# Query and key halves turned as pairs of heads, one constant product fewer, and the weights' transfers in another order

### What does this kernel compute?

```python
def _attn_ref(q, k, v):              # B=2, H=8, S=768, D=64
    block, window = (32, 16)
    k_sum = k.reshape(B, H, nb, block, D).max(axis=3)
    v_sum = v.reshape(B, H, nb, block, D).mean(axis=3)
    scores_l = scale * np.matmul(q, k.transpose(0, 1, 3, 2))
    mask_l = np.abs(pos[:, None] - pos[None, :]) < window
    scores_s = scale * np.einsum('bhsd,bhnd->bhsn', q, k_sum) + np.log(block)
    scores_l_m = np.where(mask_l, scores_l, -1000000000.0)
    a = softmax(np.concatenate([scores_l_m, scores_s], axis=-1))   # sum + 1e-09
    return np.matmul(a, np.concatenate([v, v_sum], axis=2))
# x: (1536, 512), then two layers
def _moe_ref(x, w_gate, w_val, w_out):               # d_ff = 1536
    g = x @ w_gate
    return (g * (1.0 / (1.0 + np.exp(-g))) * (x @ w_val)) @ w_out
def _moe2_ref(x, w_in, w_out, a, b):                 # d_ff = 2048
    h = x @ w_in
    P = a[0] + a[1] * h + a[2] * h**2 + a[3] * h**3
    Q = 1.0 + np.abs(b[0]) * np.abs(h) + np.abs(b[1]) * h**2
    return (P / (Q + 1e-6)) @ w_out
```

### What was edited?

A half of a query or key tile is turned by four transposes of 128 columns instead of eight products of 64 output partitions. For the first four tiles (keys of the first batch entry, the first query tile) a half is then a pair of heads' columns of one head and both tokens, so each half needs copies of 64 partitions; for all later tiles the transfer lays the two tokens apart in the slot, in pieces of 256 bytes in place of 512, and one ScalarE copy of 128 partitions takes a half. The token means of the values are no longer summed in pairs on GpSimd: TensorE takes both tokens, in four products of 128 columns for each, into four partition groups of PSUM, and VectorE copies them in four pieces. The window mask and the logarithm of 32 are added by one constant product instead of two. The second parts of w_gate and w_val are issued in steps of attention, and w_out comes in three parts instead of two.

```diff
+        split_nat = [place.rearrange("p h r d -> p (h r d)").rearrange("p (r h d) -> p r h d", r=2, h=H)
+                     for place in nat]
...
-        def vs_bank(n):
-            return psum[:, bank_number(n), :]
+        def vs_part(n, j):
+            return psum[32 * j:32 * j + NS, bank_number(n), j * P:(j + 1) * P]
...
+        W1O_PARTS = [(0, 2), (2, 4), (4, FT1)]
...
-        WEIGHTS_BEHIND = [11, 14, 17]
+        WEIGHTS_BEHIND = [8, 11, 13, 16, 19]
...
+        def by_parity(kind, b, t):
+            return kind != "v" and (kind, NTILE * b + t) not in FIRST_TURNS
...
+        def queries(n, i, a):
+            return q_T[a * D:(a + 1) * D, n % 2, :, i:TILE:2]
...
+                if by_parity(kind, b, t):
+                    sp.dma_start(split_nat[m % NAT], rows.rearrange("h (p r) d -> p r h d", r=2)
+                                 ).then_inc(nat_in[m % NAT], 16)
+                else:
+                    sp.dma_start(nat[m % NAT].rearrange("p h r d -> p h (r d)"),
+                                 rows.rearrange("h (p r) d -> p h (r d)", r=2)).then_inc(nat_in[m % NAT], 16)
...
-                if n == 0:
-                    sp.dma_start(gv_raw[:, 0:KT, at], gate_cols[:, :, at]).then_inc(w1_in[0], 16)
-                elif n == 1:
-                    sp.dma_start(gv_raw[:, KT:2 * KT, at], val_cols[:, :, at]).then_inc(w1_in[0], 16)
-                else:
+                if n == 2:
                     sp.dma_start(coef[:, 0:4], coef_a.partition_broadcast(P)).then_inc(coef_in, 16)
                     sp.dma_start(coef[:, 4:6], coef_b.partition_broadcast(P)).then_inc(coef_in, 16)
+                elif n % 3 == 0:
+                    load_gate(n // 3)
+                else:
+                    load_val(n // 3)
...
-            load_part(1)
             sp.wait_ge(scores_ready, N_G)
-            sp.dma_start(w1o_slots[:, 0:2, :], out_rows[:, 0:2, :]).then_inc(w1o_in[0], 16)
-            sp.dma_start(w1o_slots[:, 2:FT1, :], out_rows[:, 2:FT1, :]).then_inc(w1o_in[1], 16)
+            for i, (lo, hi) in enumerate(W1O_PARTS):
+                sp.dma_start(w1o_slots[:, lo:hi, :], out_rows[:, lo:hi, :]).then_inc(w1o_in[i], 16)
             for i in range(2, W_PARTS):
-                load_part(i)
+                load_gate(i)
+                load_val(i)
...
-            def pair_values(b, t):
-                m = number["v", b, t]
-                slot = nat[m % NAT]
-                pool.wait_ge(nat_in[m % NAT], 16 * (m // NAT + 1))
-                nc.gpsimd.tensor_tensor(slot[:, :, 0, :], slot[:, :, 0, :], slot[:, :, 1, :],
-                                        ALU.add).then_inc(v_paired, 1)
...
# ScalarE, take_halves
-                    if kind == "v" or r == 1:
+                    if kind == "v":
                         continue
...
+                    if by_parity(kind, b, t):
+                        if kind == "k":
+                            nc.scalar.copy(kT[b % 2][:, :, t * TILE + r:(t + 1) * TILE:2], bank).then_inc(k_copied, 1)
+                            continue
                         n = NTILE * b + t
                         if n >= 2:
                             act.wait_ge(scores_ready, GT * (n - 1))
-                        nc.scalar.mul(q_T[:, n % 2, :, 0:TILE:2], bank, SCALE).then_inc(q_copied[0], 1)
+                        nc.scalar.mul(q_T[:, n % 2, :, r:TILE:2], bank, SCALE).then_inc(q_copied[0], 1)
+                    elif kind == "k":
+                        for i in range(2 if r == 0 else 1):
+                            nc.scalar.copy(kT[b % 2][r * D:(r + 1) * D, :, t * TILE + i:(t + 1) * TILE:2],
+                                           bank[i * D:(i + 1) * D]).then_inc(k_copied, 1)
+                    else:
+                        nc.scalar.mul(queries(t, 0, r), bank[0:D], SCALE).then_inc(q_copied[0], 1)
...
-            act.wait_ge(w1o_in[1], 16)
             for j in range(1, FT1 // 2):
+                if j < len(W1O_PARTS):
+                    act.wait_ge(w1o_in[j], 16)
...
# VectorE, copy_value_sums
-                nc.vector.tensor_copy(v_win[TK:KEYS, g % VS, :], vs_bank(bank_of["v", b, 0, 0])[TK:KEYS]
-                                      ).then_inc(vsum_copied, 1)
+                for j in range(HP):
+                    nc.vector.tensor_copy(v_win[TK:KEYS, g % VS, j * P:(j + 1) * P], vs_part(bank_of["v", b, 0, 0], j)
+                                          ).then_inc(vsum_copied, 1)
...
# TensorE, use_half
                 if kind == "v":
-                    if r == 0:
-                        pe.wait_ge(v_paired, NTILE * b + t + 1)
-                        mm(vs_bank(n)[TK:KEYS], avg[:, t, :], slot[:, :, 0, :], start=(t == 0),
-                           stop=(t == NTILE - 1)).then_inc(v_summed, 1)
+                    for j in range(HP):
+                        last = mm(vs_part(n, j), avg[:, t, :], slot[:, 2 * j:2 * j + 2, r, :], start=(t + r == 0),
+                                  stop=(t == NTILE - 1 and r == 1))
+                    last.then_inc(v_summed, 1)
                     return
                 for h in range(HP):
-                    for a in range(2):
-                        last = mm(qk_bank(n)[a * D:(a + 1) * D, h, :], slot[:, 2 * h + a, r, :], ident[:],
-                                  start=(h == 0), stop=(h == HP - 1))
+                    if by_parity(kind, b, t):
+                        columns = split_nat[m % NAT][:, r, 2 * h:2 * h + 2, :]
+                    else:
+                        columns = slot[:, 2 * h + r]
+                    last = tr(qk_bank(n)[:, h, :], columns.rearrange("p i d -> p (i d)"), ident[:])
                 last.then_inc(qk_ready, 1)
...
# TensorE, scores
-                mm(bank[:, :, 0:KEYS], ident_b[:], masks[:, kind, :].unsqueeze(1).to_broadcast([P, HP, KEYS]),
+                mm(bank[:, :, 0:KEYS], pick[:], masks[:, kind, :].unsqueeze(1).to_broadcast([P, HP, KEYS]),
                    start=True, stop=False)
-                mm(bank[:, :, TK:KEYS], ones_b[:], log_b[:], start=False, stop=False)
```

More of the change, by code:

```diff
@@ L131, in attention_and_two_layers @@
         ident = sb("ident", [P, P])
-        ident_b = sb("ident_b", [P, P], BF16)
-        ones_b = sb("ones_b", [P, P], BF16)
+        pick = sb("pick", [P, P], BF16)
         masks = sb("masks", [P, 3, KEYS], BF16)
-        log_b = sb("log_b", [P, HP, NS], BF16)
         avg = sb("avg", [P, NTILE, NS])
@@ L182, in attention_and_two_layers @@
         qk_ready = sem("qk_ready")
-        k_copied = [sem(f"k_copied{i}") for i in range(2)]
+        k_copied = sem("k_copied")
+        k_odd_copied = sem("k_odd_copied")
         k_summed = sem("k_summed")
         q_copied = [sem(f"q_copied{i}") for i in range(2)]
-        v_paired = sem("v_paired")
         v_summed = sem("v_summed")
@@ L200, in attention_and_two_layers @@
         w1_in = [sem(f"w1_in{i}") for i in range(W_PARTS)]
-        w1o_in = [sem(f"w1o_in{i}") for i in range(2)]
+        w1o_in = [sem(f"w1o_in{i}") for i in range(len(W1O_PARTS))]
         w2_in_s = sem("w2_in_s")
@@ L289, in nat_read, with keys_copied @@
             kind, b, t = tile = tiles[m]
-            return (v_summed, NTILE * b + t + 1) if kind == "v" else (qk_ready, turned[(*tile, 1)] + 1)
-        def half_copied(kind, b, t, r):
-            return ({"k": k_copied, "q": q_copied}[kind][r], NTILE * b + t + 1)
+            return (v_summed, NK * b + 2 * t + 2) if kind == "v" else (qk_ready, turned[(*tile, 1)] + 1)
+        def by_parity(kind, b, t):
+            return kind != "v" and (kind, NTILE * b + t) not in FIRST_TURNS
+        def keys_copied(b, t, r):
+            if b:
+                return [(k_copied, 3 * NTILE + NK * (b - 1) + 2 * t + r + 1)]
+            return [(k_copied, 3 * t + 2 + r)] + ([(k_odd_copied, t + 1)] if r else [])
+        def queries(n, i, a):
+            return q_T[a * D:(a + 1) * D, n % 2, :, i:TILE:2]
         bank_before = {n: max((i for i in range(n) if bank_number(i) == bank_number(n)), default=None)
@@ L309, in load_tile @@
                     sp.wait_ge(*nat_read(m - NAT))
[L310 to L313, removed]
+                rows = {"q": q, "k": k, "v": v}[kind][b, :, t * TILE:(t + 1) * TILE, :]
+                if by_parity(kind, b, t):
[4 more added lines that the diff above has]
+                                 rows.rearrange("h (p r) d -> p h (r d)", r=2)).then_inc(nat_in[m % NAT], 16)
             def load_values(g):
@@ L327, in _, with load_gate, load_val @@
             w1o_slots = w1o_raw.rearrange("p (m n) -> p m n", m=FT1)
-            def load_part(i):
+            def load_gate(i):
                 at = slice(i * FP, (i + 1) * FP)
                 sp.dma_start(gv_raw[:, 0:KT, at], gate_cols[:, :, at]).then_inc(w1_in[i], 16)
+            def load_val(i):
+                at = slice(i * FP, (i + 1) * FP)
                 sp.dma_start(gv_raw[:, KT:2 * KT, at], val_cols[:, :, at]).then_inc(w1_in[i], 16)
             def load_weights(n):
```

(97 more changed lines are left out.)

### What does the profiler show before the change?

One profiled execution on the slowest core, in us unless ns is written; L12 is line 12 of the kernel. 1 busy time (PEld: TensorE's weight loads), 2 busy tenths in 40 slices (PEclk: granted clock), 3 DMA queues, 4 the chain that ended last, 5 costly groups with the idle time before them and its releaser, 6 DMA issues.

```text
span 663.6 us, 10378 instructions
## 1 busy us (share of the span) xinstructions
PE 649.8 (98%) x3772; PEld 528.2 (80%) x3772; DVE 392.5 (59%) x601; ACT 345.9 (52%) x700; POOL 366.4 (55%) x305
## 2 busy tenths in 40 slices
PE   8999998999999999999999999999999999999997
PEld 5686776888888888888888887888888888888885
DVE  4577862222224222224222238999889888888885
ACT  2465572222223222223222238888787777887774
POOL 5436473344444444444444437777767777677763
PEclk9999999999999999999999999999999999999999
DMA  8867459500000000000000050000010000010001
GB/s 231 207 165 204 126 173 388 229 0 0 0 0 0 1 0 0 0 0 0 0 0 0 0 212 10 1 1 0 1 64 1 1 1 0 16 49 1 0 1 64
DMA packets 46950, 35.62 MB, mean 54 GB/s; under 512 B 19777, under 2 KB 38209, under 8 KB 46401
## 3 DMA queue, kind: packets, MB, share of 16 engines
q1 hardware_dynamic: 46912, 35.13, 17.0%
HBM read 31.98 MB, written 3.15 MB: 53 GB/s over the span
## 4 chain that ended last, share of the span: by engine, by line
PE 91%; DVE 4%; DMA 2%; ACT 1%; issue 1%; POOL 0%; SPq 0%; DVEq 0%; POOLq 0%; ACTq 0%
PE psum L1007 16%; PE psum L1009 16%; PE psum L1008 15%; PE psum L1083 6%; PE psum L1084 6%; PE psum L1085 6%; PE psum L980 5%; PE psum L982 5%; PE psum L981 5%; PE psum L925 3%; PE psum L947 3%; DMA raw<-in_moe_w_out 2%; PE psum L969 2%; PE psum L956 2%; PE psum L920 1%; PE psum L891 1%
## 5 line engine op out<-in xcount | busy, mean ns | idle before, releaser
L1007 PE MATMUL psum<-xh,w_in 128*128 128x512 f32 (+1 forms) x480 | 188.1, 392 | 3.9 <-POOL w_in L440 3.9
L1008 PE MATMUL psum<-xl,w_in 128*128 128x512 f32 (+1 forms) x480 | 187.3, 390 | 0.0
L1009 PE MATMUL psum<-xh,w_in 128*128 128x512 f32 (+1 forms) x480 | 187.3, 390 | 0.0
L440 POOL TENSOR_TENSOR w_o<-raw,w_o 128x512 fp32r<-128x512 f32 x84 | 108.5, 1292 | 116.6 <-ACT w_o L582 84.1
L789 DVE TENSOR_TENSOR arena<-psum,arena 128x512 f32<-128x512 f32 x36 | 24.9, 691 | 195.9 <-PE psum L1009 195.9
L440 POOL TENSOR_TENSOR w_in<-raw,w_in 128x1024 fp32r<-128x1024 f32 x36 | 86.2, 2394 | 77.1 <-ACT w_in L540 77.1
L1007 PEld LDWEIGHTS psum<-xh,w_in 128*128 128x128 f32 x480 | 90.5, 189 | 23.7 <-POOL w_in L440 3.9
L1009 PEld LDWEIGHTS psum<-xh,w_in 128*128 128x128 f32 x480 | 90.4, 188 | 19.0
L1008 PEld LDWEIGHTS psum<-xl,w_in 128*128 128x128 f32 x480 | 90.5, 189 | 18.7
L502 POOL TENSOR_TENSOR arena<-arena 128x512 f32<-128x512 f32 x48 | 62.3, 1298 | 44.2 <-ACT arena L654 44.2
L582 ACT CAST w_o<-raw 128x512 fp32r (+1 forms) x36 | 22.3, 623 | 122.9 <-PE psum L982 122.9
(11 more groups left out here) (88 smaller groups left out, 1052.0 us busy)
## 6 DMA issues: line engine op xcount, KB each, us to landing
arena<-in_v SPq DMA_DIRECT2D x24, 192.0 KB, 3.2
arena<-in_moe_w_in SPq DMA_DIRECT2D x1, 4096.0 KB, 20.2
raw<-in_moe_w_gate SPq DMA_DIRECT2D x3, 1024.0 KB, 6.4
raw<-in_moe_w_val SPq DMA_DIRECT2D x3, 1024.0 KB, 8.5
raw<-in_moe_w_out SPq DMA_DIRECT2D x1, 3072.0 KB, 11.0
out<-raw SPq DMA_DIRECT2D x12, 256.0 KB, 2.3
raw<-in_moe_w_out SPq DMA_DIRECT2D x1, 2560.0 KB, 15.9
arena<-in_k SPq DMA_DIRECT2D x4, 512.0 KB, 5.1
```

What stands on the lines that cost most here:

```text
L440: nc.gpsimd.tensor_tensor(dst[LO], src, dst[HI].bitcast(F32), ALU.subtract).then_inc(lo_done, 1)
L1007: mm(bank, wh, xh[:, m, tok], start=(m == 0), stop=False)
L1008: mm(bank, wh, xl[:, m, tok], start=False, stop=False)
L1009: last = mm(bank, wl, xh[:, m, tok], start=False, stop=(m == KT - 1))
```

### What were the times without the change?

| | before |
|---|---|
| median of three runs | 667.22 us |
| profiled execution, its time | 665.62 us |
| profiled execution, its span | 663.6 us |
| PE, DVE, ACT, POOL busy | 649.8, 392.5, 345.9, 366.4 us |
| share of PE in the chain that ended last | 91% |
| PE busy from 20 to 40, 40 to 60, 60 to 80, 80 to 100, 100 to 120 us | 18.59, 19.15, 20.00, 19.09, 17.00 us |
| DMA share in the same stretches | 0.89, 0.61, 0.65, 0.56, 1.05 |
| PE clock in the same stretches | 1.00, 1.00, 1.00, 1.00, 0.91 |
| distance of two 128x512 products at full clock (chain, from 117.81 us) | 0.23 us |

### What did the forecast say?

TensorE was taken to set the pace until another engine limits; savings of 15.5 us (halves 8, constants 3, w_out wait 4.5) less 5 given back made 10.5 us, so 656.5 us, 8 times in 10 between 652 and 661.5.

### What happened to the run time?

The kernel now needs 1.3% less time.

The changed kernel takes 656.98 us, the median of four runs (656.05 to 660.16), beside 666.45 us for the kernel before in the runs at hand then: ratio 0.9868, 95% interval 0.9841 to 0.9895. The forecast was 656.5 us.

The account below looks back on a forecast made before the run.

Parts of the forecast that it names:

- The wait for w_out: TensorE at about 111 us: 3.0 us waiting plus 1.6 us half-clock products go with the new weight order, 4.5 us.
- Sixteen later halves at 0.5 us, 8 us: Attention, query and key tiles after the start: four whole transposes take 0.48 us instead of 0.98 us per half, 8 us saved.
- The second constant product at 0.13 us a step, 3 us: Attention steps: the logarithm's product goes, 0.13 us up to the next row, 24 steps, 3 us saved.
- Two microseconds for the new value means: Value token means: eight products per tile instead of one and four copies instead of one give back 2 us.
- Three microseconds for ScalarE's copies and the ring of copies on VectorE: Attention: ScalarE copies both halves before its exponentials, VectorE's ring is only a little shorter than a step; 3 us given back.
- The way it might have gone slower: Attention: 256-byte pieces fill the DMA queues, tiles and values arrive late, TensorE idles into low clock; 671 us, slower 0.04.
- a reserve of 5 us: The 5 us subtracted from 15.5: 2 us for value means, 3 us for ScalarE's copies and VectorE's ring.

### Why was the prediction right in its sum, and where its terms were not?

**The main cause.** The kernel is 9.5 us faster (666.45 to 656.98 us) because two things were taken off TensorE's path, of nearly equal weight. With the weights' new order put alone into the kernel before it took 661.82 instead of 666.36 us: 4.5 us. With the four transposes for a half alone it took 662.23 us: 4.1 us. One constant product in place of two, alone, took 665.22 us: 1.1 us. The three add up to 9.8 us; together, without the new value means, they measured 656.73 us, 9.6 less. The whole change, timed again, took 656.66 us. That the sum fits so closely is in part chance. Alone, the transposes lost 1.6 us at the wait for w_out, which the new order takes away; with all three together the profiled execution came to the scores of step 2 1.9 us later than with the transposes alone (mask product at 22.53 and 20.59 us), at a granted clock of 0.50 from 15 to 20 us instead of 0.66. And some of the 1.1 us is clock, as said below.

Where the time went, by stages of TensorE in two profiles (663.6 and 654.7 us of span; of the changed kernel's two profiles it is the second, for the first holds a stray wait of 2.6 us). The stages begin at the mask products of step 0 (15.24 and 15.15 us) and step 4 (29.36 and 31.37 us) and at the first gate product:

| stretch of TensorE | before | after | difference |
|---|---|---|---|
| start to the first score step | 15.24 | 15.15 | -0.1 |
| to the scores of step 4 | 14.12 | 16.22 | +2.1 |
| to the first gate product | 64.47 | 57.68 | -6.8 |
| to the end | 569.77 | 565.65 | -4.1 |

```profile
93.83 0.47 PE L1007 MATMUL psum<-xh,w_in 128*128 128x512 f32 x1 [0.92 <-POOL w_in L440]
89.05 0.47 PE L1029 MATMUL psum<-xh,w_in 128*128 128x512 f32 x1 [0.89 <-POOL w_in L460]
```

The first stage isn't resolved by one pair: it took 14.53 us in the changed kernel's first profile, and 15.84 and 16.33 us in two runs that left the turns as they were.

**The wait for w_out: right, mechanism and size.** The forecast put 3.0 us of waiting at about 111 us and some 1.6 us of half-clock products after it down to w_out's late transfer, and had both go: 4.5 us. The order alone gave 4.5 us, in the profile all of it after the first gate product, and what is left of that wait is 0.39 us. The measured gain of the order is that of the kernel before; with the turned halves alone in it attention ended 5.7 us earlier, but w_out's second part still landed 16.1 us after its turn, TensorE waited 3.4 us and then made about twelve products at 0.43 us instead of six, and 1.6 us of the gain were lost there. The half clock is not a fixed part of such a wait: with one constant product alone TensorE waited 3.32 us at this place and then made its products 0.23 us apart, at a granted clock of 1.00. What decides it is open.

**Sixteen later halves at 0.5 us, 8 us: the price a little high, and the loss at the start not seen.** A half's own row takes 0.50 instead of 0.98 us. But the value products in front of it (L969 of the kernel before, L991 of the changed one) now start 0.61 us before it instead of 0.51 (kernel before at 71.13 us, first profile after at 74.23):

```profile
70.62 0.69 PE L969 MATMUL psum<-pT,arena 120*64 120x64 f32 x16
73.62 0.69 PE L991 MATMUL psum<-pT,arena 120*64 120x64 f32 x16
```

From these rows to the mask product it is 1.54 us (to 75.16) instead of 1.97 (to 72.59), with the same products between but for the half; so a half is worth 0.43 us, and sixteen 7 us. In the middle of attention this is nearly all there: thirteen halves (13 x 0.43 = 5.6 us), three tiles of value means (2.80 down to 1.57 us, 1.2) and twenty constant products (0.8) make 7.6 us, of which 6.8 arrive; waits for VectorE's copies grew from 0.8 to 1.5 us there. Alone, the halves gave only 4.1 us: 6.2 in the middle, less 0.5 at the start and 1.6 at the wait for w_out. What the forecast didn't see stands at the start: it let arrival and copies limit there, and counted no loss. In the first four tiles a transpose takes one head's columns of both tokens, where a later one takes two heads' of one token. So a half of them now needs copies of 64 partitions, and such a copy takes as long as one of 128 (ScalarE 0.62 us, VectorE 0.69 us, for 512 columns). VectorE's copies and maxima of the keys and its two query copies stand end to end in the chain of the first profile after (start, us, what):

```profile
7.77 1.22 DVE raw L758
9.02 0.71 DVE arena L753
9.83 1.22 DVE raw L758
11.08 0.71 DVE arena L753
11.88 1.22 DVE raw L758
13.10 0.60 DVE arena L744
13.73 0.71 DVE arena L744
14.53 0.36 PE psum L963
```

TensorE, done with its turns earlier, waits 3.0 us for the last of them, and the products after it run at half clock: the first scores' sixteen products, 1.42 and 1.87 us, took 1.04 before. So four tiles turned in about half the time bring 0.1 us in the table's two profiles, and 0.7 in the first one. It is the same path as at w_out: an engine that finishes early waits, and here it paid again in clock.

**The second constant product at 0.13 us a step, 3 us: mis-sized.** The constants alone gave 1.1 us of 666.35, and some of that is clock: executions of the same mean clock (0.997) are 0.8 us apart (665.64 and 666.46). The 0.13 us from the small product to the scores holds about 0.09 us that come before the score products in any case: with the product gone the mask product, 0.20 us to a product of its own shape, takes 0.29 us to the scores. What went is 0.04 us a step. The Trainium skill, TensorEngine Tiling (Array Packing), section Key Properties, says that changing the tiling mode, and not just the tile, drains the engine. Mask and score products differ in it (128 x 128 and 64 x 64), so the trace agrees, and puts the price at about 0.09 us. The value products, in tiles of 64 output columns, agree too: 0.51 us to an old half in tiles of 64, 0.61 us to a new one of 128.

**Two microseconds for the new value means: wrong in its parts.** The forecast counted eight products instead of one for a tile as a cost. They are a gain, 0.50 us a tile against 0.92, since they go to four partition groups and overlap. The cost is at the copies: twelve of 128 columns take 3.8 us where three of 512 took 1.9, and TensorE waits 3.35 us for them instead of 0.99, with half clock after it. With the means put back as they were the kernel took 656.73 us, the same; the wait fell to 1.43 us there, but half clock held longer at the start of the profiled execution, so gain and cost are not told apart. The same page of the Trainium skill, TensorEngine Tiling (Array Packing), section Key Properties, says that different tiles can load weights and multiply in parallel. The trace agrees: two instructions of 512 columns took 0.92 us, so sixteen of 128 columns would take 1.84 us at that pace, and they take 0.50.

**Three microseconds for ScalarE's copies and the ring of copies on VectorE: 0.9 us seen, the loss elsewhere.** Waits for the copied probabilities come to 0.9 us in all; what holds TensorE is the start. This term stood for losses of about the size that came, at a place that was not named.

**The way it might have gone slower didn't come.** The forecast gave 4 in 100 to the 256-byte pieces filling the transfers until tiles and values come late in most steps. The share did rise, from 0.89 and 0.61 to 1.05 and 1.00 from 20 to 40 and 40 to 60 us, with 55155 packets instead of 46950; with the turned halves alone it was 1.10 and 0.94, with the weights' order alone 0.86 and 0.77. But TensorE waited 0.2 us for a tile, at the start, where the pieces are still 512 bytes: four slots ahead were enough.

So the sum, 656.5 us, came close because the terms erred both ways, and that is in part luck. By the prices measured, sixteen halves (7), constants (1.0), order (4.1 in the profiles) and value products (2.5) make about 14.5 us, where the forecast had 15.5 with nothing for the value products and 2 too much for the constants. Between the two profiles 8.9 arrive: about 5 us are lost at the start (2.0 us later at step 4, with 2.7 us of work removed ahead of it) and the rest in the middle, beside a reserve of 5 us that was meant for other places. How the loss of the start divides into waiting and half clock was not run by itself.

### What carries over to other kernels?

Read the largest wait of the bottleneck engine to its end, and count the slow products after it: here a wait of 3.0 us and the half-clock products behind it were worth 4.5 us, and an order of transfers gave as much as a rewritten inner stage. The slow products are no sure part of it: a wait of 3.3 us at the same place was followed by none in another execution. When work is taken off the bottleneck engine, ask at each boundary what it will then wait for; with two waits of over 3 us the scores of step 4 came 2.0 us later than before, though less work stood ahead of them. Price an instruction to be removed or replaced by the distance between its neighbours with and without it, not by its own row (here 0.04 us instead of 0.13 for a constant, 0.43 instead of 0.49 for a half): part of that distance belongs to the change of shape.

### What did the hardware show that was not expected?

A copy of 64 partitions takes as long as one of 128: 0.622 against 0.620 us on ScalarE, 0.698 against 0.693 us on VectorE, all of 512 columns from PSUM. A copy of a quarter of the columns takes more than a quarter: 0.289 us for 24 x 128 against 0.693 us for 24 x 512.

Waits of about the same length ended in different clocks: after 3.00 us at the wait for w_out the products stood 0.43 us apart for 3.35 us, after 3.41 us with the turned halves alone for 5.9 us, and after 3.32 us with one constant product alone they stood 0.23 us apart from the second on.

TensorE stood still for 2.62 us at 64.25 us in one execution of the changed kernel, between a mask product and the score products, with no wait on another engine in the trace, and half clock up to 73.6 us followed; the second profile has 0.30 us there. The DMA share was 1.25 from 60 to 65 us in the one and 1.14 in the other. What held it is open. It left the first profiled execution 3.4 us above the second, so a stage read from one profile can hold an event that the median does not.
